# Softmax reciprocals of a head pair: from a spread on TensorE to a broadcast through DRAM

**Profile.** How to read it: one execution, slowest core, us unless ns; L and a number is a source line. 1 busy time by engine, 2 the same in 40 slices (tenths; PEclk the granted TensorE clock), 3 DMA queues, 4 the chain that set the end, 5 groups by cost and what they waited for, 6 DMA issues and landing times.

```text
span 811.1 us, 15359 instructions
## 1 busy us (share of the span) xinstructions
PE 798.6 (98%) x5333; PEld 733.3 (90%) x5333; DVE 644.1 (79%) x1215; ACT 488.4 (60%) x897; POOL 404.9 (50%) x362
## 2 busy tenths in 40 slices
PE   8999999999999999999999999999999999999998
PEld 7999999999988988998999999988999999999997
DVE  7799899999897886676666679997777787878666
ACT  4788888888988866755655678777332222222221
POOL 3053353156568865544352465955394663919000
PEclk9899999999999999999999999999999999999999
DMA  6585564664541101100200201110210201100102
GB/s 157 119 191 121 132 163 108 137 149 120 122 110 46 37 1 53 53 1 27 79 1 27 76 3 27 53 53 2 54 38 1 79 1 53 39 27 27 40 33 85
DMA packets 67875, 53.65 MB, mean 66 GB/s; under 512 B 30496, under 2 KB 55904, under 8 KB 67808
## 3 DMA queue, kind: packets, MB, share of 16 engines
q1 hardware_dynamic: 66704, 52.16, 25.2%
q10 hardware_dynamic: 1104, 0.62, 0.3%
HBM read 27.30 MB, written 3.15 MB: 38 GB/s over the span
## 4 chain that ended last, share of the span: by engine, by line
PE 86%; DVE 5%; issue 2%; ACT 2%; SPq 1%; DMA 0%; DVEq 0%; ACTq 0%
PE ps L937 33%; PE ps L965 15%; PE ps L979 12%; PE ps L763 8%; PE ps L746 7%; PE ps L713 4%; PE ps L716 4%; PE ps L809 1%; DVE gl L2008 1%; PE ps L810 1%; PE ps L730 1%; DVE tl L2036 1%; DMA k<-stage 0%; SPq L544 0%; PE ps L786 0%
## 5 line engine op out<-in xcount | busy, mean ns | idle before, releaser
L937 PE MATMUL ps<-th,wh 128*128 128x256 f32 x840 | 238.8, 284 | 2.2 <-DVE pair L1939 1.6
L937 PE MATMUL ps<-tl,wh 128*128 128x256 f32 x840 | 237.7, 283 | 0.0
L937 PE MATMUL ps<-th,wl 128*128 128x256 f32 x840 | 237.6, 283 | 0.0
L937 PEld LDWEIGHTS ps<-th,wh 128*128 128x128 f32 x840 | 160.9, 192 | 5.5 <-DVE pair L1939 2.2
L937 PEld LDWEIGHTS ps<-tl,wh 128*128 128x128 f32 x840 | 161.0, 192 | 2.0
L937 PEld LDWEIGHTS ps<-th,wl 128*128 128x128 f32 x840 | 161.0, 192 | 0.0
L2509 POOL TENSOR_TENSOR wl<-wraw,wh 128x448 fp32r<-128x448 f32 x80 | 104.9, 1337 | 1.3
L1796 DVE TENSOR_SCALAR_CACHE_REDUCE sf<-ps 128x768 f32<-128x768 f32 x96 | 91.4, 953 | 17.3 <-PE ps L716 15.0
L1805 DVE TENSOR_TENSOR ptl<-ps,pth 128x512 fp32r<-128x512 f32 x144 | 94.8, 683 | 5.2 <-ACT pth L1186 4.9
L1186 ACT ACTIVATE pth<-ps 128x512 fp32r<-128x512 f32 x144 | 83.0, 591 | 26.0 <-PE ps L763 17.4
L1196 ACT ACTIVATE pbuf<-sf,minn 128x768 f32<-128x768 f32 x96 | 89.1, 930 | 5.1 <-DVE sf L1796 3.8
(11 more groups left out here) (161 smaller groups left out, 1786.5 us busy)
## 6 DMA issues: line engine op xcount, KB each, us to landing
k<-atile SPq DMA_DIRECT2D x30, 192.0 KB, 3.3
q<-atile SPq DMA_DIRECT2D x28, 192.0 KB, 3.4
o1raw<-in_moe_w_out SPq DMA_DIRECT2D x8, 512.0 KB, 3.7
vnat<-in_v SPq DMA_DIRECT2D x16, 192.0 KB, 3.3
wraw<-in_moe_w_in SPq DMA_DIRECT2D x24, 128.0 KB, 2.4
moved<-osb SPq DMA_DIRECT2D x16, 192.0 KB, 4.4
wraw<-in_moe_w_val SPq DMA_DIRECT2D x24, 128.0 KB, 2.6
o2raw<-in_moe_w_out SPq DMA_DIRECT2D x12, 256.0 KB, 3.0
```

Of the source, the lines that this page charges most:

```text
L937: last = pe.matmul(dst[:, 0:HC], a[w][:, j, kt, :], b[c][:, j, kt, :], start=(opened and kt == 0 and i == 0), stop=(kt == KH - 1 and i == ...
```

**Timings so far.**

| what | value |
|---|---|
| time, median of 3 runs | 809.46 us (806.4 to 811.13) |
| profiled execution, own time | 813.13 us, span of its profile 811.1 us |
| TensorE matmuls busy | 798.6 us (98%) |
| VectorE busy | 644.1 us (79%) |
| ScalarE busy | 488.4 us (60%) |
| GpSimd busy | 404.9 us (50%) |
| mean granted TensorE clock | 0.996 |

**Computes.**

```python
q_assign = np.argmax(np.einsum('bhsd,hcd->bhsc', q_n, c_n), axis=-1)   # 16 clusters, q_n and c_n normalised
k_assign = np.argmax(np.einsum('bhsd,hcd->bhsc', k_n, c_n), axis=-1)
mask = q_assign[:, :, :, None] == k_assign[:, :, None, :]
scores = scale * np.matmul(q, k.transpose(0, 1, 3, 2))                 # B=2, H=8, S=768, D=64
scores = np.where(mask, scores, -1000000000.0)
scores = scores - np.max(scores, axis=-1, keepdims=True)
attn = np.exp(scores)
attn = attn / (np.sum(attn, axis=-1, keepdims=True) + 1e-09)
x = np.matmul(attn, v)
```

**Patch.** In blocks 0, and the even ones after it, `send_masks` stands ahead of the loads of the next queries and keys. Heads 1 and 2 get masks from a tile of 32 rows in natural order (`stage0`), transposed by six matmuls, sent by two DMAs. For every pair, TensorE transposes the 12 columns of `rec` to 12 rows in one instruction (`turn`), VectorE copies these to `recrow`, SyncE stores them to DRAM (`park`) and at the start of the next even block loads each half of `rsb` by a broadcast (`land`). `spread`, `spread_out` and the widening on GpSimd are gone. The `rec` tile is now exactly 12 columns. For the last pair, the row is kept in a tile of its own, its reciprocals come earlier in VectorE's order, and TensorE's waits on `reciprocals_copied` at the start of the MLP are reduced.

```diff
         def whole(head, parity):
-            return filled(head, parity, DMAS) - (3 if parity else 7) * 16
+            first = isinstance(head, int) and head == 0
+            return filled(head, parity, DMAS) - (5 if parity else 7 if first else 9) * 16
+        def singly(fixed):
+            return fixed in (-1, 0)
+        def pairs_up(u, fixed):
+            return u == 1 and (fixed is None or 1 <= fixed < NH)
@@ SyncE, send_masks
                     for i, dst in enumerate((q2, k2)):
+                        if singly(fixed):
+                            sp.dma_start(dst[D:D + NC, u].bitcast(F32), stage0[i * NC:(i + 1) * NC, :].bitcast(F32))\
+                              .then_inc(qk_assembled[u], 16)
+                            continue
                         for odd in range(2):
...
+                def park():
+                    if not pairs_up(u, fixed):
+                        return
+                    apart(sp)
+                    sp.wait_ge(reciprocals_copied, pair + 1)
+                    sp.dma_start(recpark.rearrange("s (t p) -> (s t) p", p=P), row_of(fixed)).then_inc(reciprocals_parked, 16)
+                def land():
+                    if not spreads(u, fixed):
+                        return
+                    apart(sp)
+                    sp.wait_ge(reciprocals_parked, 16 * pair)
+                    if fixed != 2:
+                        sp.wait_ge(attention_written, 2 * (pair - 1))
+                    for s in range(2):
+                        sp.dma_start(rsb[s * D:(s + 1) * D, :], recpark[s:s + 1, :].to_broadcast([D, S]))\
+                          .then_inc(reciprocals_spread, 16)
@@ SyncE, order of a block
                 if u == 0:
+                    own.land()
                     own.assemble(True)
                     own.next_v()
                     own.assemble(False)
+                    own.send_masks()
                     own.next_qk()
                     own.move_half()
                     own.behind()
-                    own.send_masks()
                 else:
...
                     own.send_masks()
+                    own.park()
@@ TensorE
-            def spread(at):
...
-                for t in range(NT):
-                    last = pe.transpose(spread_slot(fixed)[:, t // 3, (t % 3) * P:(t % 3 + 1) * P],
-                                        rsb[:, t * P:(t + 1) * P], ident[:, :])
-                last.then_inc(reciprocals_spread, 1)
+            def turn(at):
...
+                if fixed == NH - 3:
+                    slot_free(pe, n, fixed, ASG_AT)
+                pe.wait_ge(reciprocals_done, n + 1)
+                pe.transpose(rec_slot(fixed), rec[:, :, :].rearrange("p s t -> p (s t)"), ident[:, :]).then_inc(reciprocals_turned, 1)
@@ TensorE, order of an even block: spread(here) ahead of probs_t(here, 1) is gone; of an odd block:
                     probs_t(here, 6)
+                    turn(here)
                     assign(here, SECOND)
@@ ScalarE
-                def spread_out():
-                    if spreads(u, fixed):
-                        act.wait_ge(reciprocals_spread, pair)
-                        act.activation(two(rsb[:, :]), spread_slot(fixed)[:, :, 0:HALF], ACT.Copy).then_inc(reciprocals_copied, 1)
@@ VectorE, in an odd block behind cut(4)
+                def row():
+                    if not pairs_up(u, fixed):
+                        return
+                    dve.wait_ge(reciprocals_turned, pair + 1)
+                    if on(fixed, "asg"):
+                        dve.wait_ge(assignment_products, n + 4)
+                    if fixed != 1:
+                        dve.wait_ge(reciprocals_spread, 2 * 16 * pair)
+                    dve.tensor_copy(row_of(fixed), rec_slot(fixed)).then_inc(reciprocals_copied, 1)
@@ VectorE, last head
             head15.low(1)
+            head15.reciprocals()
             head15.low(2)
             head15.low(3)
             head15.low(4)
+            head15.row()
...
             first_sum(0)
-            head15.reciprocals()
@@ GpSimd
-                        pool.wait_ge(reciprocals_copied, pair)
+                        pool.wait_ge(reciprocals_spread, 2 * 16 * pair)
...
-                    if u == 1 and on(fixed, "pt"):
...
-                        pool.tensor_scalar(rsb[:, :].rearrange("p (t s d) -> p t s d", t=NT, s=2),
-                                           rec[:, :, 0:NT].rearrange("p s t -> p t s").unsqueeze(3)
-                                           .to_broadcast([P, NT, 2, D]), 1.0, 0.0, ALU.mult, ALU.add).then_inc(reciprocals_widened, 1)
```

More of the change, by code:

```diff
@@ L136, in build @@
         den = place("den", [P, 2, 8], F32, C0, 1280)
-        rec = place("rec", [P, 2, 8], F32, C0, 1344)
+        rec = place("rec", [P, 2, NT], F32, C0, 1344)
         cst = place("cst", [P, 8], F32, C0, 1408)
@@ L174, in build @@
         stage = place("stage", [4 * NC, NT // 2, P], F32R, O10, HB)
+        stage0 = place("stage0", [2 * NC, S], F32R, O10, HB)
         asum = place("asum", [P, 2 * NT, NC], F32, O10, 2 * HB)
@@ L177, in build @@
         ccat = place("ccat", [P, 2 * D], F32, O10, 2 * HB + 1024)
+        recrow = place("recrow", [2 * NT, P], F32, O10, 2 * HB + 1536)
+        recpark = nc.dram_tensor("recpark", (2, S), F32, kind="Internal").ap()
         mskin = place("mskin", [P, NT, 2 * NC], F32R, C0, 1664)
+        recrow_last = place("recrow_last", [2 * NT, P], F32, C0, 1664)
         masks0 = place("masks0", [P, 2, NT, D + NC], F32R, PB0, NT * HB)
@@ L239, in build @@
         reciprocals_done = sem("reciprocals_done")
-        reciprocals_widened = sem("reciprocals_widened")
+        reciprocals_turned = sem("reciprocals_turned")
+        reciprocals_copied = sem("reciprocals_copied")
+        reciprocals_parked = sem("reciprocals_parked")
         reciprocals_spread = sem("reciprocals_spread")
-        reciprocals_copied = sem("reciprocals_copied")
         attention_written = sem("attention_written")
@@ L341, in on, with rec_slot, row_of @@
             return fixed is None or present(fixed, kind)
-        def spread_slot(fixed):
-            return ps_w[1] if fixed == NH else ps_s
+        def rec_slot(fixed):
+            return ps_s[0:2 * NT, 1, HALF:HALF + P] if fixed == NH - 1 else assign_bank(fixed)[0:2 * NT, HALF:HALF + P]
+        def row_of(fixed):
+            return (recrow_last if fixed == NH - 1 else recrow)[:, :]
         def spreads(u, fixed):
@@ L512, in load_out2 @@
                 sp.dma_start(o2raw[f % NO2][:, :], w_out2[f * P:(f + 1) * P, :]).then_inc(out_loaded[f % NO2], 16)
-            SyncWork = namedtuple("SyncWork", "weights_ahead assemble next_qk next_v move_half send_masks behind")
+            SyncWork = namedtuple("SyncWork", "weights_ahead assemble next_qk next_v move_half send_masks behind park land")
             def work(n, u, fixed, pair):
@@ L580, in behind @@
                         load_out1(0)
-                return SyncWork(weights_ahead, assemble, next_qk, next_v, move_half, send_masks, behind)
+                def park():
[14 more added lines that the diff above has]
+                          .then_inc(reciprocals_spread, 16)
+                return SyncWork(weights_ahead, assemble, next_qk, next_v, move_half, send_masks, behind, park, land)
             def blk(n, u, fixed, pair):
@@ L623, in _ @@
             head1.send_masks()
+            head1.park()
             blocks(sp, blk)
             head14, head15, head16 = (work(*at(n)) for n in range(NH - 2, NH + 1))
+            head14.land()
             head14.weights_ahead()
@@ L629, in _ @@
             head15.move_half()
+            head15.park()
+            head16.land()
             head16.move_half()
@@ L694, in scores @@
                 h, s, number, ts = scored(n, u, fixed, t)
-                if t == 0 and spreads(u, fixed):
-                    pe.wait_ge(reciprocals_copied, pair)
                 if ts == 0:
@@ L718, in scores @@
                 last.then_inc(scores_done, 1)
-            def spread(at):
+            def turn(at):
                 n, u, fixed, pair = at
-                if not spreads(u, fixed):
+                if not pairs_up(u, fixed):
                     return
[L724 to L728, removed]
-                for t in range(NT):
-                    last = pe.transpose(spread_slot(fixed)[:, t // 3, (t % 3) * P:(t % 3 + 1) * P],
-                                        rsb[:, t * P:(t + 1) * P], ident[:, :])
-                last.then_inc(reciprocals_spread, 1)
+                if fixed == NH - 3:
+                    slot_free(pe, n, fixed, ASG_AT)
+                pe.wait_ge(reciprocals_done, n + 1)
+                pe.transpose(rec_slot(fixed), rec[:, :, :].rearrange("p s t -> p (s t)"), ident[:, :]).then_inc(reciprocals_turned, 1)
             def probs_t(at, j):
@@ L740, in probs_t @@
                     pe.wait_ge(scores_cut, 4)
+                if fixed == NH - 3 and j == 8:
+                    pe.wait_ge(reciprocals_copied, pair + 1)
```

(34 more changed lines are left out.)

**Effect.** Change in run time: +0.85%.

The changed kernel takes 814.99 us (median of 7 runs, 810.51 to 818.72), the one before, run beside it, 807.72 us (7 runs, 805.77 to 811.13). The ratio is 1.0085, with a 95% interval of 1.0064 to 1.0106: slower, where faster was forecast, and outside the range. The profiled execution has a span of 816.9 us against 811.1 us.

A forecast was written before the change was run, and what follows sets the result against it. TensorE was taken to bound the kernel up to about 300 us. Its net gain of 5.3 - 0.9 - 0.4 = 4.0 us, plus 1 us at the end of attention, gave 809.5 - 5 = 804.5 us, range 800 to 810.

The forecast's parts named there:

- the tail: End of attention: last product with the reciprocals no longer waits for the copy, GpSimd 0.8 us ahead; counted as 1 us gained.
- The strongest way to a slower kernel: SyncE's queue: broadcasts, 384 KB a pair, delay masks past their slack by 1.5 us in six pairs; 814 us; slower: chance 0.12.
- the spread on TensorE: Eight spreads of the reciprocals, each six transposes taking 0.66 us of the chain; removing them frees 5.3 us on TensorE.
- what replaces it: On TensorE, eight single transposes (0.9 us) and three more mask transposes in each of heads 1 and 2 (about 0.4 us together).
- SyncE's added work: Even blocks: the store of the reciprocals, its landing and two broadcast loads put the assembly back some 5 us.
- sending the masks first: Even blocks: masks ahead of the next loads and the move give back 4 us, which should just hold.
- the eight small copies: VectorE, over 90% busy from 60 to 260 us, gets eight small copies, which its slack should hold.
- The copies and widenings taken from ScalarE and GpSimd: 6.5 us of ScalarE copies and 6.7 us of GpSimd widening go, but lie off the path.

**Why the prediction was wrong.**

**The main cause.** The kernel got slower because the new route set GpSimd free too early at the end of attention. Before, GpSimd had to wait for the last reciprocals and widen them, which put its last addition of output halves behind two subtractions of VectorE. After, that addition starts 4.6 us earlier and runs on top of the second of them, which took 2.02 us instead of 0.96 us. (The first took 1.81 instead of 0.68 us, beside another operation of GpSimd that had also moved up.) The hidden layer's operand behind them came late: TensorE waited 2.4 us for it and 4.1 us in further waits for VectorE, where it had waited 1.5 us in all, and 5.1 us were lost within 35 us, at full clock.

Four runs show it. One added wait that keeps back GpSimd's last addition gave back 4.7 us (810.3 us). With this wait and the masks sent earlier besides (810.25 us), the first subtraction still took 1.82 us, the second 0.41 us, and the stretch of 37.4 us was down to 31.9 us. The last pair alone put on its old route gave back everything by the median (808.57 us, ratio 1.0000). That pair alone put on the new route in the kernel before made it slower (811.88 us, ratio 1.0041). Over the traces of both kernels and all twelve variants the same holds: where the last addition started 4.2 to 4.3 us behind the last product with the values, which is so in three, this stretch took 37.4 to 38.7 us; where it started 7.2 to 7.8 us behind, in the other eleven, 30.7 to 32.7 us.

**The step that failed outright: the tail.** The prediction said that GpSimd would be 0.8 us ahead at the end of attention and counted 1 us of gain for it. It was 4.6 us ahead, 1.4 us of it with the whole of attention, the rest with the 0.83 us widening, the wait for the reciprocals and earlier starts in its own queue, and being ahead cost 5.1 us. VectorE was the engine that mattered there, and its subtractions got longer by what GpSimd did beside them. The sign was wrong, not only the size. The strongest way to a slower kernel was looked for elsewhere, in masks delayed by the broadcasts. TensorE waited for no DMA up to 295 us, and a version that sends the masks 2 us earlier in odd blocks ran the same. That this rival's 814 us lies beside the measured 815 us is luck.

**The term that was mis-sized: the spread on TensorE.** It was priced at its full 0.66 us a pair, 5.3 us in all less 1.3 us for what replaces it, because the chain of waits ran through it. Attention became 1.4 us shorter, not 4.0 us, and in its middle three pairs of heads took 92.2 instead of 92.4 us. Right behind the spread stood a product that needs VectorE's last low parts, and those came no earlier: the product started 0.98 us after that subtraction began, and 0.74 us without the spread. With six idle transposes put into the gap, attention took 1.8 us more, not 4.6 us. A chain that goes through work of a busy engine says that this work was last, not by how much: the next releaser stood 0.24 us behind. When VectorE made these low parts earlier, TensorE used the gap (15.45 us of the period became 14.94 us), but it then waited for the masks, made later, and the other part of the period grew from 15.22 to 15.74 us: the period of 30.7 us for a pair is held by VectorE's order at more than one place.

**What was right.** SyncE's added work delays the assembly of an even block, by 3.65 us, where some 5 us were forecast, and sending the masks first makes up for it. VectorE bears the eight small copies of 0.27 us: moved to ScalarE, they left the period as it was. The two smaller parts of the change alone (masks sent first in even blocks, single masks for heads 1 and 2) ran at ratio 1.0000. The copies and widenings taken from ScalarE and GpSimd were off the path, as said; what the forecast missed is that GpSimd's had been holding it back.

**What stays open.** The last pair on the new route alone explains 3.3 us of the 7.3 us by which the medians differ. Some of the rest is TensorE's clock. Its mean was below 1.000 in six of the seven executions of the changed kernel (0.9967 over the seven; the one at 1.000 took 810.51 us), and 0.9987 over 29 of the kernel before. Taking the missing share of the clock as lost time, an estimate, that is 2.7 against 1.1 us. The version with the last pair on the old route ran at full clock in 11 of 12 executions, and at equal clock it is 2 us slower than the kernel before (808.6 against 806.4 us), so that its ratio of 1.0000 is in part owed to the clock; why is not shown. From the third down projection to the end the profiled execution took 2.1 us more than before. Over the versions, whose MLP is the same, this stretch lies between 510.7 and 516.3 us, so it isn't put down to the change. Why the tail went well in many executions once ScalarE made the small copy (805.3 to 815.6 us) was seen in one trace, where GpSimd came later by itself, and not isolated.

**What to carry to other kernels.**

Before pricing work that is taken off the busiest engine, look at what its next instruction waits for: if that comes a moment later, the work filled a hole, and only the difference is gained. Idle instructions in its place settle this in one run. And before taking work or a wait off an engine that isn't on the path, look at what it will run beside once it is early; for VectorE and GpSimd, where both read two tiles from SBUF, an added wait on GpSimd can be worth more than its work removed (4.7 us back for one wait here). And when two versions lie 1 to 3 us apart, compare their granted clocks before their medians.

**What the runs showed of the hardware.**

VectorE's operations on two SBUF tiles stretch while GpSimd works. Over the whole trace of the kernel before, `hid<-hid,curve` (128x512) took 0.69 us where GpSimd was idle (22 of them, none over 0.69) and 1.16 us on average, up to 1.78 us, where it was busy (26). Those with one operand from PSUM did not: `hid<-ps,snap` (128x256) took 0.41 to 0.42 us in all 120, 71 of them beside GpSimd, and `ptl<-ps,pth` (128x512) 0.66 to 0.69 us in all 144, 96 of them beside GpSimd. So in these operations it is not a matter of both engines being busy, but of where VectorE's operands lie.

The Trainium skill, SBUF — State Buffer, section Who interferes with whom, states it so: "A DVE instruction with two SBUF inputs contends with a GpSimd instruction that reads SBUF". It calls the shared ports an exclusive lock, and says that the order of issue decides which of the two is blocked. The trace agrees: the subtraction that takes 0.41 us undisturbed started 0.4 us into GpSimd's addition of 2.13 us and ended 0.3 us behind it, after 2.02 us, and the two kinds of operations with one PSUM input never stretched.

The start differs between the profiled executions. In the kernel before, TensorE had stood idle for 0.56 us at 18.9 to 19.5 us, and at about 20.4 us its granted clock fell: 0.50 of full speed from 22 to 26 us, which is the level of 1.2 GHz, and back to 1.00, 2.4 GHz, by 28 us. With the last pair on the old route it had stood idle for 0.41 us there, and the clock stayed at 1.00. A score product of 128x384 took 0.59 us for two at full clock and 0.99 us in the low stretch. The transposes for head 4 started at 44.8 us before, at 44.8 us in the changed kernel and at 41.3 us with the old route for the last pair. So up to 3.5 us between two executions comes from the start, and a span alone says little about a change of 1 us: stretches must be compared from a mark behind it. The clock can fall again later: in the kernel before with the last pair alone on the new route it was at 0.50 from 294.4 to 297.8 us, after TensorE had stood idle for 1.3 us up to 287.3 us and for 1.9 us up to 293.4 us. In the changed kernel it stayed at 1.00 behind idle stretches of 0.7 and 1.7 us in the same places.
